# Column softmax weights turned in 32x32 blocks and moved between partitions by transfers

**Trace summary.** One profiled execution on the slowest core, in us unless ns is written; L12 is line 12 of the kernel. 1 busy time (PEld: TensorE's weight loads), 2 busy tenths in 40 slices (PEclk: granted clock), 3 DMA queues, 4 the chain that ended last, 5 costly groups with the idle time before them and its releaser, 6 DMA issues.

```text
span 1122.9 us, 18052 instructions
## 1 busy us (share of the span) xinstructions
PE 1102.5 (98%) x6514; PEld 895.3 (80%) x6515; DVE 621.9 (55%) x1370; ACT 401.1 (36%) x752; POOL 201.8 (18%) x297
## 2 busy tenths in 40 slices
PE   6999999999999999999999999999999999999997
PEld 3777777777777777777777889989998989888895
DVE  7684573764854854845744576744343336476342
ACT  4444334434434433443343355232221124154121
POOL 1000020020020020110110303522232232333231
PEclk9999999999999999999999999999999999999999
DMA  9496296493791890930130301367111122645110
GB/s 341 152 302 210 94 292 185 147 313 111 199 313 59 257 306 19 313 97 1 39 75 1 132 2 39 108 179 196 47 49 45 47 66 65 188 91 142 40 53 25
DMA packets 73009, 149.87 MB, mean 133 GB/s; under 512 B 11231, under 2 KB 12511, under 8 KB 72928
## 3 DMA queue, kind: packets, MB, share of 16 engines
q1 hardware_dynamic: 59696, 115.34, 35.3%
q0 software_dynamic: 13248, 33.71, 9.9%
HBM read 131.11 MB, written 92.01 MB: 199 GB/s over the span
## 4 chain that ended last, share of the span: by engine, by line
PE 90%; DVE 4%; DMA 3%; issue 1%; ACT 1%; POOL 0%; SPq 0%; DVEq 0%; POOLq 0%; ACTq 0%
PE bank L513 28%; PE bank L515 27%; PE bank L514 27%; PE bank L546 3%; PE bank L564 1%; DMA raw<-w_dram 1%; PE bank L580 1%; PE bank L588 1%; DMA y_buf<-w_out_dram 1%; DMA win<-w_in_dram 1%; PE bank L524 1%; PE bank L553 1%; DVE w_lo L1341 1%; PE bank L796 0%; PE bank L595 0%
## 5 line engine op out<-in xcount | busy, mean ns | idle before, releaser
L513 PE MATMUL bank<-wout_lo,gT_hi 128*128 128x512 f32 x544 | 215.1, 395 | 0.2 <-DVE gT_lo L1208 0.2
L515 PE MATMUL bank<-wout_hi,gT_hi 128*128 128x512 f32 x544 | 212.2, 390 | 0.0
L514 PE MATMUL bank<-wout_hi,gT_lo 128*128 128x512 f32 x544 | 212.0, 390 | 0.0
L1198 DVE TENSOR_TENSOR g_buf<-g_buf,bank 128x512 f32<-128x512 f32 (+1 forms) x144 | 94.2, 654 | 109.9 <-ACT g_buf L938 109.8
L513 PE MATMUL bank<-xgT_lo,w_hi 128*128 128x256 f32 x512 | 144.6, 282 | 1.1 <-DVE w_lo L1341 0.5
L515 PE MATMUL bank<-xgT_hi,w_hi 128*128 128x256 f32 x512 | 143.8, 281 | 0.0
L514 PE MATMUL bank<-xgT_hi,w_lo 128*128 128x256 f32 x512 | 143.8, 281 | 0.0
L938 ACT ACTIVATE g_buf<-bank 128x512 f32<-128x512 f32 (+1 forms) x144 | 82.5, 573 | 152.8 <-PE bank L515 151.3
L406 POOL DMA_INDIRECT rows_dram<-y_buf,row_i x34 | 36.2, 1066 | 543.3 <-DVE row_i L1298 535.7
L1208 DVE TENSOR_TENSOR gT_lo<-g_buf,gT_hi 128x512 fp32r<-128x512 f32 (+1 forms) x144 | 95.2, 661 | 65.0 <-ACT gT_hi L946 63.4
L946 ACT CAST gT_hi<-g_buf 128x512 fp32r<-128x512 f32 (+1 forms) x144 | 86.0, 597 | 124.4 <-DVE g_buf L1198 124.3
(11 more groups left out here) (219 smaller groups left out, 1730.8 us busy)
## 6 DMA issues: line engine op xcount, KB each, us to landing
rows_dram<-x_in_dram SPq DMA_DIRECT2D x17, 4128.0 KB, 25.2
xq<-rows_dram POOLq DMA_DIRECT2D x88, 128.0 KB, 2.8
raw<-w_dram SPq DMA_DIRECT2D x20, 512.0 KB, 7.7
raw<-w_dram SPq DMA_DIRECT2D x10, 1024.0 KB, 11.1
X<-x_in_dram SPq DMA_DIRECT2D x8, 1024.0 KB, 12.0
XT<-xT_in_dram SPq DMA_DIRECT2D x7, 1024.0 KB, 5.6
win<-w_in_dram SPq DMA_DIRECT2D x4, 1024.0 KB, 13.0
y_buf<-w_out_dram POOLq DMA_DIRECT2D x6, 512.0 KB, 6.6
```

The lines of the kernel that those rows point to most:

```text
L513: pe.matmul(o, l_hi, r_lo, start=first, stop=False)
L514: pe.matmul(o, l_lo, r_hi, start=False, stop=False)
L515: return pe.matmul(o, l_hi, r_hi, start=False, stop=last)
L1198: dve.tensor_tensor(g_buf[:, n, 0:w], g_buf[:, n, 0:w], up_b[n][:, 0:w], ALU.max).then_inc(g_ready, 1)
```

**Old kernel.**

- time, median of 3 runs: 1125.03 us (1124.58 to 1125.99)
- profiled execution: span from its first to its last instruction: 1122.9 us
- PE busy: 1102.5 us (98%)
- DVE busy: 621.9 us (55%)
- ACT busy: 401.1 us (36%)
- POOL busy: 201.8 us (18%)
- chain that ended last: PE 90%, DVE 4%, DMA 3%
- DMA queue q1: 59696 packets, 115.34 MB, 35.3% of 16 engines

**Computes.**

```python
# attention: B, H, S, Ns, D = 8, 8, 512, 32, 64; for each batch and head
scores2 = scale * np.matmul(state, x.transpose(0, 1, 3, 2))   # Ns x S
scores2 = scores2 - scores2.max(-1, keepdims=True)
a2 = np.exp(scores2)
a2 /= a2.sum(-1, keepdims=True) + 1e-09
sread = np.matmul(a2, x)                                      # Ns x D
# xread: the row softmax of x @ state^T, times state
# concatenated: 8 x (512 + 32) = 4352 tokens of width 512, then
# moe:  g = leaky_relu(x @ w_in);  x = g @ w_out              (512 -> 2048 -> 512)
# moe2: top-1 of 8 experts, relu(x @ w1) @ w2, times two gates (512 -> 1024 -> 512)
```

**Patch.** For batches 1 to 7, VectorE turns `a2T` in blocks of 32x32 into `a_flat` at `f == 11` (`turn_a2`). In this form each block lies on the partitions of its head pair. Sixteen transfers on SP's queue (`move_a2`), each of 32 partitions x 4 x 64 elements, bring the blocks to the partitions of their tokens, back into `a2T`. `read_states` takes its weights from there and waits for all sixteen. PE's turns and VectorE's copies from PSUM of these batches are gone. On SP's queue the two `clear_pair` of `f == 7` now come behind `load_stT` and the sixteen transfers. Batch 0 stays as it was.

```diff
+        def a2_rows(p0, p1, c):
+            return a2T[p0:p1, :, :].rearrange("p g s -> p (g s)").rearrange("p (t c n) -> p t c n", t=4, c=DC)[:, :, c, :]
 ...
+            def move_a2(a):
+                sp.wait_ge(a2_blocks_ready, 2 * a)
+                for c in range(DC):
+                    blocks = a_flat[NS * c:NS * c + NS, :].rearrange("p (t q n) -> p t q n", t=4, q=DC)
+                    for q in range(DC):
+                        sp.dma_start(a2_rows(NS * q, NS * q + NS, c), blocks[:, :, q, :]).then_inc(a2_rows_in, 16)
 ...
                 if b + 2 < B:
                     sp.wait_ge(scT_ready, b + 2)
                     load_XT(b + 2)
+                    sp.wait_ge(v_ps, NV * b + NV)
+                    load_stT(b + 2)
+                move_a2(b + 1)
+                if b + 2 < B:
                     clear_pair(b, 3 * b)
                     clear_pair(b, 3 * b + 1)
-                    sp.wait_ge(v_ps, NV * b + NV)
-                    load_stT(b + 2)
                     sp.wait_ge(sread_ps, b + 2)
                     load_x(b + 2)
 ...
             def read_states(a):
-                pe.wait_ge(a2_ready, 2 * a + 2)
+                if a == 0:
+                    pe.wait_ge(a2_ready, 2)
+                    weights = a_flat
+                else:
+                    pe.wait_ge(a2_rows_in, 16 * DC * DC * a)
+                    weights = a2T[:, :, :].rearrange("p g s -> p (g s)")
                 pe.wait_ge(X_in_s, 16 * a + 16)
 ...
                 elif f == 12 and a is not None:
 ...
-                    flip_a2(a, 0, aux[0])
-                    flip_a2(a, 1, aux[1])
 ...
+            def turn_a2(a, g):
+                dve.wait_ge(a2T_ready, 2 * a + g + 1)
+                dve.wait_ge(a_turned, 2 * a + 2)
+                dve.transpose(a_flat.rearrange("p (k j n) -> p j k n", j=2, n=NS)[:, g], a2T[:, g, :].rearrange("p (k n) -> p k n", n=NS)).then_inc(a2_blocks_ready, 1)
 ...
                     if a is not None:
-                        if f == 12:
-                            keep_a2(a, 0, aux[0])
-                            keep_a2(a, 1, aux[1])
+                        if f == 11:
+                            turn_a2(a, 0)
+                            turn_a2(a, 1)
```

More of the change, by code:

```diff
@@ L194, in build @@
         aT_hi_done, aT_lo_done, a2_ps, a2_ready = sem("aT_hi_done"), sem("aT_lo_done"), sem("a2_ps"), sem("a2_ready")
+        a2_blocks_ready, a2_rows_in = sem("a2_blocks_ready"), sem("a2_rows_in")
         sread_ps, read_kept, read_turned, sread_kept = sem("sread_ps"), sem("read_kept"), sem("read_turned"), sem("sread_kept")
@@ L563, in read_states @@
                             q = 2 * P * t + 2 * NS * c
-                            last = pe.matmul(aux[0][D * i:D * i + D, P * u:P * u + P], a_flat[:, q:q + 2 * NS], X[:, t, P * c:P * c + P],
+                            last = pe.matmul(aux[0][D * i:D * i + D, P * u:P * u + P], weights[:, q:q + 2 * NS], X[:, t, P * c:P * c + P],
                                              start=(t == 0), stop=(t == 3))
```

**Estimate beforehand.** The prediction took PE to bound the kernel where the change acts. Seven layers of 6.9 us standing make 48 us; less 7 us for removed turns this is +41 us, so 1166 us, 8 times in 10 between 1148 and 1186.

**After the run.**

| | before | after |
|---|---|---|
| time, median | 1124.8 us (1124.56 to 1125.99, 4 runs) | 1192.74 us (1191.08 to 1193.38, 4 runs) |
| ratio | 1 | 1.06, 95% interval 1.0588 to 1.0613 |
| span of the profiled execution | 1122.9 us | 1191.2 us |

The change makes the kernel 67.9 us slower. From the page of the profile after: span, busy times, the shares of PE and of its clock in 40 slices, one queue, the chain by engine, and the issues of the new transfers.

The account below looks back on a forecast made before the run.

Parts of the forecast that it names:

- the mechanism: In seven layers PE, without slack, waits at the product with X for sixteen serial SP transfers: 6.9 us each, 48 us together.
- the distance between issues: On SP's queue, sixteen transfers issued 0.47 us apart, so the sixteenth some 7.0 us after the first.
- The row: Profile row of SP's issues: four in a row took 1.88 us, 0.47 each, and a single one 0.37.
- a forecast of 2.8: After the sixteenth issue at about 477.0 us: a small transfer lands 2.8 to 3.1 us after issue, the last at about 479.8.
- PE coming 0.3 us later than forecast: In the layer shown, PE comes to the product with X at 472.9 us; VectorE's turns end at 469.9.
- the stall: At the product with X, PE stands 6.9 us a layer; 5.4 us at an issue of 0.37 us.
- comes slowly out of its wait: After PE's wait: could, like 256-byte packets or GpSimd's row writes, add 2 to 3 us a layer, giving 1180 or more.
- one of 7: PE's eight turns, 1.03 us together, removed once in each of seven layers: a gain of at most 7 us.
- the later clearing transfers: Two large clearing transfers start some steps later in the layer, should finish before the next batch's loads: no cost.
- what the removal is worth alone: If the sixteen transfers land before 473 us, only the removal of PE's turns counts: about 1119 us.

**Why the prediction was right in its direction and wrong in its size.**

**The main cause.** The change takes 0.86 us of PE work out of a layer (6.0 us over seven) and puts in its place a chain of sixteen transfers that ends 8.4 us after PE comes for its result. With all sixteen transfers kept and only PE's wait for them taken away (the product then reads weights of other tokens), the kernel took 1118.93 us, against 1192.74 with the wait and 1124.8 before it. The time goes into sixteen issues that follow one another on SP (0.658 us apart, 9.87 us from the first to the last) plus 1.89 us of landing, and into PE's clock, which falls by the wait. With eight transfers of sixteen the kernel took 1160.36 us; with a quarter of the bytes in each of the sixteen 1192.82 us. So the number of issues in a row sets it and not the data.

**The sum, as measured.** PE stands for 58.8 us over seven layers (8.4 us each). At the low clock it loses 14.8 us, read from the starts of its matmuls in the trace. PE's turns removed give back 6.0 us, from the kernel without the wait (1118.93 against 1124.94 us of the kernel before beside it). 58.8 + 14.8 - 6.0 = 67.6 us, and 67.9 were measured. The term of the clock has a run of its own: with 36 unused matmuls in each wait, which keep PE busy, the kernel took 1180.12 us, 12.6 us less; its seven products started 1.5 us later in all, counted from the first issue, so that it could not win the whole 14.8 us.

**Right: the mechanism.** The prediction said that PE has no slack at this place, that the sixteen issues are serial on one queue, that PE arrives about 3 us after the first issue and stands until the last lands, and that nothing gives the wait back. All of it is in the trace: PE came to the product 3.3 us after the first issue, stood for 8.48 us in the layer shown, and the distance from one layer's product to the next grew from 78.9 us to 88.3 or more. It forecast a slower kernel, and +41 us; the measured +67.9 us lie outside its range, whose top was 1186 us.

**Wrong: the distance between issues.** It was taken as 0.47 us, from four issues that read device memory, and gave 7.0 us from the first to the last. These transfers, from one part of on-chip memory to another, were 0.658 us apart and gave 9.87 us. The row was of the right queue and not of the same kind of transfer; which of the differences (source, destination, shape) makes the issue dearer was not tested, only that the bytes do not. Two smaller terms went the other way: landing in 1.89 us for a forecast of 2.8, and PE coming 0.3 us later than forecast. Together the stall was 8.4 us in a layer for 6.9, 10.8 us more in all.

**Wrong: PE's clock was left out of the sum.** The prediction named a PE "that comes slowly out of its wait" as a way to 1180 us or more, but its central value had nothing for it. The granted clock was 1.00 for the first 2.4 us of the wait, fell during the next microsecond and was 0.50, 1.2 GHz, for the rest; it was 0.50 for 4.1 us of the work that followed. The product went from 1.97 to 3.68 us and the matmul after it from 0.50 to 0.80 us. With matmuls in the wait the clock stayed at 2.4 GHz and the product took 1.97 us, although the same transfers filled the DMA engines. The Trainium skill, TensorE: Matmul & The Clock Gate, Part 1, says that the half clock is the state after idling and that work must come first before the full clock is granted; the trace agrees with 0.50 at the end of the wait and in the first 4.1 us of work. The trace before had no such wait between its layers (PE busy 98%), but at its end, behind the last matmul at 1116.0 us, the granted clock falls from 1.00 to 0.50.

The longer stall (10.8 us), the clock (14.8 us) and the gain of 6.0 us for one of 7 make 26.6 of the 26.7 us between 1166 and 1192.7.

**Right: the later clearing transfers cost nothing.** The change also puts two large transfers that clear rows in device memory behind the sixteen; the prediction gave them no cost. In the kernel without the wait they start as late as in the change, after the last issue, and the time fell below that of before. The forecast of what the removal is worth alone, 1119 us, was met by that kernel with 1118.93 us.

The Trainium skill says, in DMA: Bandwidth & Descriptors, section Issuing engines are not separate DMA queues, that the time to initiate a transfer is usually small against the transfer itself, and that more issuing engines save only that time. For a single transfer that holds here too, with 0.60 us of issue against 1.89 us of landing. But the landings overlap and the issues do not: sixteen issues took 9.87 us, and with five of the sixteen issued by GpSimd the kernel took 1176.69 us, 16 us less. The expectation for that was 22 us; in three of seven layers SP's last transfer landed 3.3 to 4.6 us after its issue and PE waited 7.0 to 7.9 us, and why is open.

**What to carry to other kernels.**

Before work is taken from the busiest engine and given to a chain of transfers, add up the chain from its first input to its last landing, with the number of issues times the time of one, and hold it against the time at which the busy engine comes for the result. If the chain is longer, the engine loses the difference, and PE its clock as well, in this kernel in waits of 2.4 us as in those of 8. Ways out would be to start the chain earlier, to read its result later, or to use fewer and larger transfers; none of these was tried here. Take the issue time from a transfer with the same kind of source and destination.

**What the runs showed of the hardware that was not expected.**

- A transfer between parts of on-chip memory held SP for 0.60 us and the next followed 0.64 to 0.66 us after the one before; four reads of device memory in a row took 1.88 us. With a quarter of the bytes it was still 0.63 us. The same transfer held GpSimd for 0.55 us.
- With half as many transfers PE waited 2.4 to 4.6 us and lost 14.1 us by its clock over seven layers, nearly as much as the 14.8 us that waits of 7.6 to 9.1 us cost it. After the shortest wait, 2.38 us, the granted clock was still 1.00 when work began and 0.53 over the next 3.6 us: the fall can come when the wait is over.
- Of the sixteen transfers split over two engines, the last one of SP landed 1.9 to 2.2 us after its issue in four layers and 3.3 to 4.6 us in three.
- 36 matmuls whose results nobody uses, put into a wait of 8.4 us, made the kernel 12.6 us faster.
